# The gate's convolution moved into the attention steps, with single buffers for q and k

## What was changed

The first tap of a finished block of x runs on ScalarE at turn 6 of the next step, and the other four taps on VectorE at turns 8 and 10 of that step and 0 and 4 of the step after it, for blocks 0 to 6. Block 7 is convolved after the attention. The `gate` tile, which is now alive during the attention, takes room that others had: `qq` and `kk` become one buffer each (they were two), so that the load of the next step's q and k waits until GpSimd has split this step's, and SyncE issues it after the copies of the one-hot rows (`place_hot`), also at the start. `pick` is written over `is_best`, and some tiles share room with others that live at another time. The convolution's weights are loaded ahead of the attention.

```diff
+TAP_AT = 6
+CONV_AT = {8: (1,), 10: (2,), 0: (3,), 4: (4,)}
...
-        qq = [sb(f"qq{r}", [P, 2, S]) for r in range(2)]
-        kk = [sb(f"kk{r}", [P, 2, S]) for r in range(2)]
+        qq = sb("qq", [P, 2, S])
+        kk = sb("kk", [P, 2, S])
...
             def load_twice(n):
-                r = n % 2
-                if n == 2:
+                if n == 1:
                     for a in range(2):
                         sp.wait_ge(first_lo[a], 2)
-                if n > 2:
-                    sp.wait_ge(q_split, 2 * (n - 2))
-                    sp.wait_ge(k_split, 2 * (n - 2))
...
+                if n > 1:
+                    sp.wait_ge(q_split, 2 * (n - 1))
+                    sp.wait_ge(k_split, 2 * (n - 1))
+                sp.dma_start(qq[:, :, :], heads(qqT, n).rearrange("a p s -> p a s")).then_inc(qq_in, 16)
+                sp.dma_start(kk[:, :, :], heads(kkT, n).rearrange("a p s -> p a s")).then_inc(kk_in, 16)
...
-            load_twice(1)
             load_v(0)
+            sp.dma_start(conv_sb[:, :, :], conv_wT.rearrange("(c p) k -> p c k", p=P)).then_inc(conv_in, 16)
+            place_hot(0)
             for n in range(STEPS):
-                place_hot(n)
+                if n + 1 < STEPS:
+                    load_twice(n + 1)
                 if n + 2 < STEPS:
                     load_qk(n + 2)
-                    load_twice(n + 2)
                 if n + 1 < STEPS:
                     load_v(n + 1)
+                    place_hot(n + 1)
...
+            def tap(n):
+
+                c, b = n // B, n % B
+                if n == 0:
+                    act.wait_ge(const_pool, 6)
+                    act.wait_ge(conv_in, 16)
+                act.wait_ge(x_ready, 2 * (n + 1))
+                act.activation(gate[:, c, b, :], xT[:, c, b, 0:S], ACT.Copy,
+                               scale=conv_sb[:, c, 0:1]).then_inc(tap_ready, 1)
...
                 if i == LOGITS_AT and n + 2 < STEPS:
                     copy_lgT(n + 2)
+                if i == TAP_AT and n > 0:
+                    tap(n - 1)
...
-            tap(0, 0)
             for n in range(CT * B):
-                if n + 1 < CT * B:
-                    tap((n + 1) // B, (n + 1) % B)
                 sigmoid_of(n)
...
+            def conv(n, k):
+                c, b = n // B, n % B
+                if k == 1:
+                    eng.wait_ge(tap_ready, n + 1)
+                    if n == 0:
+                        eng.wait_ge(const_pool, 6)
+                else:
+                    eng.wait_ge(conv_chain, (KT - 2) * n + k - 1)
+                eng.scalar_tensor_tensor(
+                    out=gate[:, c, b, :], in0=xT[:, c, b, k:k + S], scalar=conv_sb[:, c, k:k + 1],
+                    in1=gate[:, c, b, :], op0=ALU.mult, op1=ALU.add).then_inc(conv_ready if k == KT - 1 else conv_chain, 1)
...
                 if i == ODD_X_AT and n > 0:
                     take_x(2 * n - 1)
+                for k in CONV_AT.get(i, ()):
+                    if 0 <= n - (1 if k < 3 else 2) < CT * B - 1:
+                        conv(n - (1 if k < 3 else 2), k)
...
-            for n in range(CT * B + 1):
-                if n < CT * B:
-                    conv(n)
-                if n > 0:
-                    gate_values(n - 1)
+            for k in range(1, KT):
+                conv(CT * B - 1, k)
+            for n in range(CT * B):
+                gate_values(n)
```

More of the change, by code:

```diff
@@ L100, in build @@
         w_out_sb = sb("w_out_sb", [P, CT, DM])
-        w_outT_sb = sb("w_outT_sb", [P, CT, DM])
         conv_sb = sb("conv_sb", [P, CT, KT])
-        gate_w = sb("gate_w", [P, CT, D])
         out_gates = sb("out_gates", [P, CT, BLK])
@@ L115, in build @@
         gate, gate_start = top("gate", [P, CT, B, S], xT_start)
+        w_outT_sb, start = top("w_outT_sb", [P, CT, DM], xT_start)
+        gate_w, start = top("gate_w", [P, CT, D], start)
+        centT, start = top("centT", [P, P], start)
+        cent_n, start = top("cent_n", [P, 2, D], start)
+        cent_sq, start = top("cent_sq", [P, D], start)
+        cent, start = top("cent", [P, D], start)
+        assert start >= gate_start + 4 * 2 * B * S
         w1_odd, start = top("w1_sb1", [P, CT, F], end)
@@ L126, in build @@
         ctx = ExitStack()
[L128 to L133, removed]
-        qq = [sb(f"qq{r}", [P, 2, S]) for r in range(2)]
-        kk = [sb(f"kk{r}", [P, 2, S]) for r in range(2)]
+        qA = [[sb(f"qA{r}{a}", [P, S], F32R) for a in range(2)] for r in range(2)]
+        qB = [[sb(f"qB{r}{a}", [P, S], F32R) for a in range(2)] for r in range(2)]
+        kA = [[sb(f"kA{r}{a}", [P, S], F32R) for a in range(2)] for r in range(2)]
+        kB = [[sb(f"kB{r}{a}", [P, S], F32R) for a in range(2)] for r in range(2)]
+        qq = sb("qq", [P, 2, S])
+        kk = sb("kk", [P, 2, S])
         qk = [sb("qk0", [P, 2, S]), nc.alloc_sbuf_tensor_at("qk1", [P, 2, S], F32, offset=w2_in_start)]
@@ L144, in build @@
         k_take = sb("k_take", [P, 1])
-        qA = [[sb(f"qA{r}{a}", [P, S], F32R) for a in range(2)] for r in range(2)]
-        qB = [[sb(f"qB{r}{a}", [P, S], F32R) for a in range(2)] for r in range(2)]
-        kA = [[sb(f"kA{r}{a}", [P, S], F32R) for a in range(2)] for r in range(2)]
-        kB = [[sb(f"kB{r}{a}", [P, S], F32R) for a in range(2)] for r in range(2)]
+        cent_s = sb("cent_s", [P, 6])
+        cent_w = sb("cent_w", [P, H, BLK])
         lgT = sb("lgT", [P, HALF])
@@ L157, in build @@
         is_best = sb("is_best", [P, 4 * T, C])
-        pick = sb("pick", [P, 4 * T, C])
         first = sb("first", [P, 4 * T])
@@ L174, in build @@
         shares = [sb(f"shares{i}", [P, HALF]) for i in range(2)]
-        assert nc.sbuf_base <= xT_start
+        assert nc.sbuf_base <= gate_start, (nc.sbuf_base, gate_start)
         ctx.close()
         ctx = everything
+        w1_sb = [sb("w1_sb0", [P, CT, F]), w1_odd]
+        w2_hi = [sb("w2_hi0", [P, FT, DM], F32R), w2_hi_odd]
+        w2_lo = [sb("w2_lo0", [P, FT, DM], F32R), w2_lo_odd]
         y_row = sb("y_row", [P, TT, ROW])
@@ L206, in build @@
         blank = sb("blank", [P, ROW])
-        w1_sb = [sb("w1_sb0", [P, CT, F]), w1_odd]
-        w2_hi = [sb("w2_hi0", [P, FT, DM], F32R), w2_hi_odd]
-        w2_lo = [sb("w2_lo0", [P, FT, DM], F32R), w2_lo_odd]
         rows_in = sb("rows_in", [P, ROW])
@@ L233, in build @@
         cent_w_ready = sem("cent_w_ready")
-        qq_in = [sem(f"qq_in{r}") for r in range(2)]
-        kk_in = [sem(f"kk_in{r}") for r in range(2)]
+        qq_in = sem("qq_in")
+        kk_in = sem("kk_in")
+        conv_in = sem("conv_in")
         qk_in = [sem(f"qk_in{r}") for r in range(2)]
@@ L369, in load_twice @@
             def load_twice(n):
-                r = n % 2
-                if n == 2:
+                if n == 1:
                     for a in range(2):
                         sp.wait_ge(first_lo[a], 2)
-                if n > 2:
-                    sp.wait_ge(q_split, 2 * (n - 2))
-                    sp.wait_ge(k_split, 2 * (n - 2))
-                sp.dma_start(qq[r][:, :, :], heads(qqT, n).rearrange("a p s -> p a s")).then_inc(qq_in[r], 16)
-                sp.dma_start(kk[r][:, :, :], heads(kkT, n).rearrange("a p s -> p a s")).then_inc(kk_in[r], 16)
+                if n > 1:
[3 more added lines that the diff above has]
+                sp.dma_start(kk[:, :, :], heads(kkT, n).rearrange("a p s -> p a s")).then_inc(kk_in, 16)
             def load_v(n):
@@ L437, in _ @@
                 sp.dma_start(tile[:, :, :], w.rearrange("(c p) n -> p c n", p=P)).then_inc(weights_in, 16)
-            sp.dma_start(conv_sb[:, :, :], conv_wT.rearrange("(c p) k -> p c k", p=P)).then_inc(weights_in, 16)
             sp.wait_ge(x_ready, 2 * STEPS)
@@ L486, in split @@
                     done = 4 * (2 * (n - 1) + a)
-                    pool.wait_ge(qq_in[r], 16 * (n // 2 + 1))
+                    pool.wait_ge(qq_in, 16 * (n + 1))
                     if n >= 2:
                         pool.wait_ge(s_ready, UNITS * (n - 1))
-                    pool.tensor_scalar(qA[r][a][:, :], qq[r][:, a, :], SCALE, 1.0, ALU.mult, ALU.mult).then_inc(pool_split, 1)
-                    pool.wait_ge(kk_in[r], 16 * (n // 2 + 1))
-                    pool.tensor_scalar(kA[r][a][:, :], kk[r][:, a, :], -1.0, 1.0, ALU.mult, ALU.mult).then_inc(pool_split, 1)
+                    pool.tensor_scalar(qA[r][a][:, :], qq[:, a, :], SCALE, 1.0, ALU.mult, ALU.mult).then_inc(pool_split, 1)
+                    pool.wait_ge(kk_in, 16 * (n + 1))
+                    pool.tensor_scalar(kA[r][a][:, :], kk[:, a, :], -1.0, 1.0, ALU.mult, ALU.mult).then_inc(pool_split, 1)
                     pool.wait_ge(pool_split, done + 1)
-                    pool.tensor_scalar(qq[r][:, a, :], qq[r][:, a, :], q_take[:, 0:1], 1.0, ALU.mult, ALU.mult).then_inc(pool_split, 1)
+                    pool.tensor_scalar(qq[:, a, :], qq[:, a, :], q_take[:, 0:1], 1.0, ALU.mult, ALU.mult).then_inc(pool_split, 1)
```

(42 more changed lines are left out.)

## What the kernel has to compute

```python
scores = scale * np.matmul(q, k.transpose(0, 1, 3, 2))      # B=2, H=8, S=768, D=64
scores = np.where(mask, scores, -1000000000.0)              # same cluster only
...
x = np.ascontiguousarray(attn_out.transpose(0, 2, 1, 3)).reshape(B, S, H * D)

xp = np.concatenate([np.zeros((B, K - 1, D)), x], axis=1)   # K = 5, D = 512
for k in range(K):
    gate_pre += conv_w[k][None, None, :] * xp[:, k:k + S, :]
gate = 1.0 / (1.0 + np.exp(-gate_pre))
val = x @ w_val
out = gate * val @ w_out
...
h = np.maximum(x[b, s] @ w1[e], 0.0)                        # 8 experts, one per token
out[b, s] = p[e] * (h @ w2[e])
```

## Where the time went without the edit

| what | value |
|---|---|
| median of 3 runs | 576.19 us (575.03 to 576.70) |
| the profiled execution | 576.82 us, its span 575.1 us |
| TensorE busy over the span | 546.1 us (95%) |
| VectorE busy | 353.5 us (61%) |
| ScalarE busy | 273.5 us (48%) |
| convolution on VectorE (L1126) | 32 operations, 32.5 us, mean 1017 ns |
| from the first scores to the last x | 21.12 to 258.64 us |
| value projection on TensorE (L872) | 128 matmuls, 258.77 to 300.30 us |
| TensorE, VectorE, ScalarE busy from 180 to 230 us | 49.41, 37.82, 35.95 us |

### One profiled run, no edit

One profiled execution on the slowest core, in us unless ns is written; L12 is line 12 of the kernel. 1 busy time (PEld: TensorE's weight loads), 2 busy tenths in 40 slices (PEclk: granted clock), 3 DMA queues, 4 the chain that ended last, 5 costly groups with the idle time before them and its releaser, 6 DMA issues.

```text
span 575.1 us, 10050 instructions
## 1 busy us (share of the span) xinstructions
PE 546.1 (95%) x3372; PEld 420.9 (73%) x3373; DVE 353.5 (61%) x649; ACT 273.5 (48%) x481; POOL 129.7 (23%) x133
## 2 busy tenths in 40 slices
PE   3789999999999999989999998999999999999994
PEld 1776767677777777745554447999999999999994
DVE  6486868686868687649982510555556547555551
ACT  3466767676767677644324110333334435333330
POOL 1727272727272720000000070010000000000100
PEclk9989999999999999999999998999999999999998
DMA  8905050505050105007930044616383274745641
GB/s 307 344 2 193 27 193 29 193 27 193 29 193 29 29 28 175 2 1 258 309 112 1 2 183 175 210 47 227 129 260 101 78 269 152 217 172 187 223 152 33
DMA packets 34427, 78.96 MB, mean 137 GB/s; under 512 B 4787, under 2 KB 6871, under 8 KB 34392
## 3 DMA queue, kind: packets, MB, share of 16 engines
q1 hardware_dynamic: 29464, 67.29, 35.1%
q0 software_dynamic: 2240, 6.31, 2.9%
q10 hardware_dynamic: 2688, 4.93, 2.7%
HBM read 63.52 MB, written 12.88 MB: 133 GB/s over the span
## 4 chain that ended last, share of the span: by engine, by line
PE 89%; DMA 4%; issue 2%; DVE 2%; ACT 2%; POOL 0%; SPq 0%; ACTq 0%; POOLq 0%; DVEq 0%
PE sq L953 20%; PE pv L814 12%; PE misc L796 11%; PE pv L965 5%; PE pv L966 5%; PE pv L970 5%; PE sq L885 4%; PE sq L872 4%; PE st L872 4%; PE st L885 3%; PE sq L785 3%; PE st L786 3%; PE st L785 3%; PE sq L786 3%; DMA qk<-in_qkT 2%
## 5 line engine op out<-in xcount | busy, mean ns | idle before, releaser
L953 PEld LDWEIGHTS sq<-rowsT,w_sb 128*128 128x128 f32 x1024 | 118.4, 194 | 2.8 <-DVE rowsT L1227 1.5
L953 PE MATMUL sq<-rowsT,w_sb 128*128 128x128 f32 x1024 | 118.6, 277 | 1.3 <-DVE rowsT L1227 1.3
L603 ACT ACTIVATE prob<-prob,row_min 128x768 f32<-128x768 f32 x96 | 89.3, 930 | 13.8 <-DVE prob L1064 13.5
L796 PEld LDWEIGHTS misc<-ident,prob 128*128 128x128 f32 x576 | 66.0, 142 | 29.4 <-ACT prob L603 15.5
L796 PE MATMUL misc<-ident,prob 128*128 128x128 f32 x576 | 81.9, 278 | 2.9 <-DVE probT L1071 1.8
L1071 DVE COPY probT<-misc 128x384 f32<-128x384 f32 x96 | 53.4, 557 | 45.9 <-PE misc L796 45.9
L1153 DVE TENSOR_TENSOR w_lo<-w_in,w_hi 128x1024 fp32r<-128x1024 f32 x64 | 74.4, 1221 | 4.2 <-ACT w_hi L682 3.7
L713 ACT ACTIVATE hidden_hi<-sq 128x512 fp32r<-128x512 f32 x32 | 19.1, 598 | 121.1 <-PE sq L953 121.1
L814 PE MATMUL pv<-probT,v_tok 128*64 128x384 f32 x384 | 72.3, 497 | 4.0 <-ACT lg_tok L582 2.3
L595 ACT ACTIVATE probT<-misc 128x384 f32<-128x384 f32 x96 | 47.0, 489 | 60.1 <-PE misc L796 60.1
L682 ACT ACTIVATE w_hi<-w_in 128x1024 fp32r<-128x1024 f32 x64 | 62.9, 1048 | 16.0 <-DMA w_in<-in_w 9.9
(11 more groups left out here) (176 smaller groups left out, 772.1 us busy)
## 6 DMA issues: line engine op xcount, KB each, us to landing
w_in<-in_w SPq DMA_DIRECT2D x32, 512.0 KB, 4.5
w_sb<-in_w SPq DMA_DIRECT2D x32, 512.0 KB, 3.4
qk<-in_qkT SPq DMA_DIRECT2D x8, 768.0 KB, 4.7
qq<-in_qqT SPq DMA_DIRECT2D x8, 768.0 KB, 6.1
kk<-in_kkT SPq DMA_DIRECT2D x8, 768.0 KB, 7.9
scattered<-blank SPq DMA_DIRECT2D x21, 257.0 KB, 6.9
rows_in<-scattered ACTq DMA_DIRECT2D x18, 257.0 KB, 3.9
v_tok<-in_v SPq DMA_DIRECT2D x16, 192.0 KB, 2.5
```

Of the source, the lines that this page charges most:

```text
L603: act.activation(p[:, :], p[:, :], ACT.Exp, scale=-1.0, bias=row_min[:, u % KEPT_MIN:u % KEPT_MIN + 1], accum_out=sums[k % 2][:, 2 * (j % ...
L796: mm = pe.transpose(misc[:, g, cols(j)], prob[u % KEPT][:, cols(3 * g + j)], ident[:, :])
L953: mm = pe.matmul(banks[f // 4][:, (f % 4) * P:(f % 4 + 1) * P], w1_sb[r][:, c, f * P:(f + 1) * P], rowsT[:, c, :], start=(c == 0), stop=(c ...
```

## Measured

New time over old: 1.0218, so slower.

The changed kernel takes 588.34 us (median of 4 runs, 586.91 to 592.23) where the kernel before takes 576.35 us (4 runs beside it, 575.03 to 576.70). The ratio is 1.0218, 95% interval 1.0172 to 1.0264: slower by about 12 us. The profiled execution is the longest of the four, 592.23 us with a span of 590.5 us.

The account below looks back on a forecast made before the run. TensorE was taken to set the gate stage's time and to be busy 98% of the attention steps. Sum: 576.2 + 0 (gate) + 2 (attention) - 2.5 (start) = 575.7 us, range 571 to 581.

Parts of the forecast that it names:

- Gate stage: Where the convolution ran before: taking seven of eight convolutions away saves 0 us, since TensorE's value matmuls take some 41 us.
- Start: Before scores begin: next step's q and k loads go after the one-hot copies, gate-weight matmuls become the limit, 2.5 us less.
- Attention: Seven of eight steps: added VectorE and ScalarE work fits by amount but not everywhere; 0.3 us a step, 2 us more.
- the convolution at the fourth turn: In an attention step: pushes the next capping and the copy behind it by about 1.2 us; copy about 0.3 us late.
- the tap's length: ScalarE's added operation in seven of eight attention steps: about 0.84 us each.
- Single buffers: At the start: q and k loads sent after the one-hot copies should land in 2.2 to 3.6 us; 2.5 us less.

## Looking back

### Why the prediction was wrong

The main cause: in these traces VectorE operations whose two tensor operands both lie in SBUF do not run beside GpSimd's splitting of q and k; one waits for the other. The change made the split late, by giving q and k one buffer each, so that it fell onto two such operations of VectorE that choose the clusters, and it added four more of them, the convolution, to each step. With GpSimd's splits after the first cut to 8 of 768 columns and all else of the change kept, the attention stage took 238.3 us, against 258.3 us with the full split and 237.5 us in the kernel before. (That kernel leaves most of q and k unsplit; its results are not those of the program, and only its times are used.)

The forecast was 575.7 us, 571 to 581, and the time was 588.34 us. Its terms one by one:

- Gate stage, forecast 0 us: right. TensorE's value matmuls set it, and from the first of them to the last gate product it takes 42.1 us with the convolution and without it. This is why the change had nothing to win there, however much work it took off VectorE.
- Start, forecast 2.5 us less, because the loads of the second step's q and k go behind the copies of the one-hot rows and the gate-weight matmuls become the limit: right, 2.8 us. Scores begin at 18.33 instead of 21.12 us, when those matmuls end (14.65 to 18.33 us).
- Attention, forecast 2 us more: here it failed; it is 20.8 us more in the profiled execution, and in the medians an estimated 15 us (12.0 + 2.8, if the gain at the start is as large there and nothing else moved). The failed step was to price each convolution at 1.02 us, its length in the gate stage, where GpSimd was idle, and to check only whether VectorE had room for it. Beside the split one of the four took 1.96 to 2.00 us in each of five steps, and one of the two choices 2.05 to 2.06 us instead of 0.56 us. As plain work the forecast was even too high: with nearly all of GpSimd's split out of the way the four operations a step cost 0.8 us over the whole attention. There the convolution at the fourth turn put the next capping 0.9 us later, not 1.2. (The forecast also took the tap's length as 0.84 us, which is the sigmoid's; a tap took 0.92 us.)
- Single buffers: the forecast saw them only as a gain at the start. They were the larger part of the loss. With the convolution back behind the attention and the single buffers kept, the kernel took 585.42 us and the attention stage 250.6 us, 13.1 us over before. With two buffers and the convolution in the attention it took 579.32 us and 242.3 us, 4.8 us over. The two sum to 17.9 us. Of the other 2.9 us, 1.6 us lies in one early step, the one from GpSimd's second to its third split (36.1 us with both, 34.5 us with the single buffers alone); why the two together cost more there was not tested. The medians show no such rest: 10.4 and 4.3 us for the two alone, 12.0 us for the whole change.

How the single buffers do this: the load of the next q and k can be issued only after the split has emptied the buffer, and SyncE issues it after the one-hot copies (141.83 us in one step); the data were there at 146.36 us. Measured to the first choice with two operands, the split began 12.1 us ahead of it instead of 14.2 us, and it needs 14.0 us undisturbed. Before, it ended 0.27 us ahead of that choice. No wait of TensorE for the copies of the one-hot rows or for GpSimd's split shows inside the steps; it is VectorE's delay that reaches TensorE, as 13.4 us of waits for VectorE's copies against 1.8 us before.

The hint stood in the trace of the kernel before. The first choice with two SBUF operands by all its occurrences (durations min/median/max in ns):

```profile
L1043 DVE TENSOR_TENSOR is_best<-lg_tok,best x7: 557/558/2377, 29.8 to 205.2; 128x384 f32<-128x384 f32 x7
```

One of seven took 2377 ns, the one at 29.8 us, two operations before the end of GpSimd's split for the second step (16.94 to 31.80 us); the other six, all outside a split, took 558 ns. Which operations suffer shows in the changed kernel's trace: the cappings (0.94 to 0.96 us), the copies out of PSUM (0.55 us) and the reductions (0.54 us) keep their length through the whole split; the choices and the convolution do not. Two operands in SBUF are not the whole of it: a short operation on the row sums, with one tensor operand of 6 columns, takes 0.16 us away from the split and up to 1.73 us beside it.

```profile
88.75 1.73 DVE L1080 TENSOR_SCALAR sums<-sums 128x6 f32<-128x6 f32 x1
```

The kernel before pays for this too, 0.64 to 0.66 us in each of six steps. With the splits after the first cut to 8 columns, the operation took 0.16 us in every step after the first.

The Trainium skill, page "SBUF — State Buffer", section "Who interferes with whom", says that a VectorE instruction with two SBUF inputs contends with a GpSimd instruction that reads SBUF; the page's section "Summary: rules for kernel authors" says that of such a pair the second to issue blocks until the first is done. For instructions with two SBUF inputs these runs agree that they are hit (0.56 us to 2.06 us for the choice). They differ in how long: the choice of the changed kernel's second step took 4.39 us, from 59.08 to 63.47 us, and beside it GpSimd ran the rest of one operation and two whole ones after it (59.44 to 61.29 and 61.21 to 63.05 us), so it did not get in when the first was done.

```profile
59.08 4.39 DVE L1047 TENSOR_TENSOR is_best<-lg_tok,best 128x384 f32<-128x384 f32 x1
```

```profile
59.44 1.85 POOL L501 TENSOR_TENSOR qB<-qq,qA 128x768 fp32r<-128x768 f32 x1
61.21 1.84 POOL L504 TENSOR_TENSOR kB<-kk,kA 128x768 fp32r<-128x768 f32 x1
```

What stays open: no trace shows the other executions of the changed kernel, 586.91 to 588.78 us, so the 20.8 us are those of one execution, the longest. The second step alone accounts for much of it, 36.1 us from one split to the next against 28.9 us (47.97 to 84.10 us): the 4.39 us choice left TensorE idle for 3.2 us, and the granted clock, 1.00 from 48 to 63.5 us, was 0.76 from there to 78 us; score matmuls came every 0.32 us for a while, the pace of 1.2 GHz, instead of every 0.18 us, that of 2.4 GHz. It is no accident of this one execution: with the convolution back behind the attention and the single buffers kept, the same choice took 4.38 us in that step, and the granted clock was 0.89 from 63 to 78 us. Whether each execution has it was not tried. Why one operation with a single operand in SBUF is hit and others are not was not tried either.

### What to carry to other kernels

Before work is moved beside another engine, read the length of the same kind of operation while that engine runs, not in the stage it is taken from, and look at the maximum of a group as well as its mean or median: here one occurrence at four times the median pointed to the neighbour. A buffer that is made single moves every operation that waits for its data; look for what the work it feeds must be out of the way of, and by how much (here 0.27 us). And work taken off an engine that is nearly as long as the one that bounds a stage buys nothing there.

### What the hardware showed that was not expected

- An operation of VectorE can stand through several of GpSimd's in a row: 4.39 us for a choice of 0.56 us, beside three operations of GpSimd, and 4.38 us in the same place with the convolution back behind the attention. At other places VectorE gets in between and GpSimd is the one that waits, 1.54 us for an operation of 0.83 us, and 2.57 us for one of 1.84 us.
- With two buffers for q and k the convolutions inside the split kept 1.01 to 1.08 us; the price was paid by GpSimd and came back through the choice behind it, which took 1.60 us instead of 0.56 us. The operation that became longer was not the one that was added.
- Leaving out nearly all of GpSimd's split, with the whole convolution in the attention, gave 571.58 us, 3.4 us less than the kernel before (574.99 us); the scores begin 3.2 us earlier in it (17.89 against 21.12 us). As most of q and k is not split there, tokens may go to other experts, so this is no gain of a working kernel.
